# Order of SyncE's transfers in a fused attention and mixture kernel: swaps before loads, zero tiles and token stores moved to later steps

## The diff under test

Inside a step head 0's swap of the high part is issued first, then q's loads, then its swap of the low part, then k's loads. The token store beside expert 1's weights is left out of those steps. The five later steps zero 3, 3, 3, 3 and 5 tiles instead of 4 each and store tokens from tile 0 on, instead of tile 4 on. The last zeros are 11 tiles instead of 8 and are issued after the last load of v instead of before it; then 7 tiles of tokens are stored, not 3.

```diff
-        REST_TILES = 4
-        LAST_TILES = SLOT_TILES - REST_TILES * (PAIRS - 3 - 2 * KD)
+        REST_TILES, UNLOADED_TILES = 3, 5
+        LAST_TILES = SLOT_TILES - REST_TILES * (PAIRS - 4 - 2 * KD) - UNLOADED_TILES
...
-            def swap(n, par, h):
+            def swap_high(n, par, h):
 
                 sp.wait_ge(hi_done, 2 * n - 1 + h)
                 sp.dma_start(columns(other(h), n, LOW_AT[h], S).bitcast(F32), high(n, h)[:, 0:S].bitcast(F32)
                              ).then_inc(swapped[par][h], 16)
+
+            def swap_low(n, par, h):
+
                 sp.wait_ge(lo_done, 2 * n - 1 + h)
                 sp.dma_start(columns(other(h), n, HIGH_AT[h], 2 * S).bitcast(F32), low(n, h).bitcast(F32)
                              ).then_inc(swapped[par][h], 16)
 
+            def swap(n, par, h):
+                swap_high(n, par, h)
+                swap_low(n, par, h)
+
             def load_step(n, par, more=True):
+                swap_high(n + 1, 1 - par, 0)
                 if more:
                     sp.wait_ge(qk_tr, QC * n + QC)
-                    load_qk(n + 3, 1 - par)
-                swap(n + 1, 1 - par, 0)
+                    load_half(n + 3, 0, 1 - par)
+                swap_low(n + 1, 1 - par, 0)
+                if more:
+                    load_half(n + 3, 1, 1 - par)
                 sp.wait_ge(pv_done, 2 * n)
                 load_v(n)
                 swap(n + 1, 1 - par, 1)
...
             def weights_step(m, e, odd):
                 load_step(m + KD * e, odd)
-                if e:
-                    save_tile(m - 1)
...
-                zero_tiles((n - 2 * KD - 1) * REST_TILES, REST_TILES)
-                save_tile(n - KD - 1)
+                zero_tiles((n - 2 * KD - 1) * REST_TILES, REST_TILES if more else UNLOADED_TILES)
+                save_tile(n - 2 * KD - 1)
...
-            zero_tiles(SLOT_TILES - LAST_TILES, LAST_TILES)
             sp.wait_ge(pv_done, 2 * (PAIRS - 1))
             load_v(PAIRS - 1)
+            zero_tiles(SLOT_TILES - LAST_TILES, LAST_TILES)
             sp.dma_start(alpha_sb[:], ...).then_inc(alpha_loaded, 16)
-            for t in range(PAIRS - KD - 3, (B - 1) * FULL):
+            for t in range(PAIRS - 2 * KD - 3, (B - 1) * FULL):
                 save_tile(t)
```

## What the kernel has to compute

```python
# q, k, v: (B=4, H=8, S=576, D=64), float32
mask = block_i >= block_j                      # blocks of 64 positions
scores = np.where(mask, q @ k.T / 8, -1e9)
attn = softmax(scores)                         # with 1e-9 in the denominator
x = (attn @ v).transpose(0, 2, 1, 3).reshape(2304, 512)

# tokens with x @ w_skip > 0 go to their best of 8 experts (F = 1024)
h = np.maximum(xc[mask] @ w1[e], 0.0)
y[mask] = gate_w[mask, None] * (h @ w2[e])
out[do_compute] = xc + y                       # the others keep x

# dense part, F = 2048
h = x @ w_in
g = np.maximum(h, 0.0) + alpha * np.minimum(h, 0.0)
return g @ w_out
```

## Where the time went without the edit

| what | before |
|---|---|
| median of 3 runs | 849.57 us |
| profiled execution, its time and its span | 852.48 us, 850.6 us |
| TensorE matmul busy | 803.5 us (94%) |
| chain that ended last, TensorE's share | 81% |
| TensorE waiting for a swap, to 215 us | 4.7 us in 3 waits, longest 2.7 us |
| such waits after 100 us | 2.0 us in 2 waits |
| SyncE's six issues of q and k in one step | 128.24 us to 132.60 us |
| last x_all store issued, first gather issued | 228.91 us, 235.92 us |
| mean DMA rate, 87 to 140 us, and 202 to 224 us | 229 GB/s, 216 GB/s |

### Its profile

One profiled execution on the slowest core, in us unless ns is written; L12 is line 12 of the kernel. 1 busy time (PEld: TensorE's weight loads), 2 busy tenths in 40 slices (PEclk: granted clock), 3 DMA queues, 4 the chain that ended last, 5 costly groups with the idle time before them and its releaser, 6 DMA issues.

```text
span 850.6 us, 15177 instructions
## 1 busy us (share of the span) xinstructions
PE 803.5 (94%) x5137; PEld 703.3 (83%) x5138; DVE 444.4 (52%) x934; ACT 257.0 (30%) x621; POOL 258.1 (30%) x191
## 2 busy tenths in 40 slices
PE   6899999999579999999679999999999999999997
PEld 5687787877469898999569899989999999999996
DVE  4678776878854344234644644444444434444432
ACT  5465564665422313233311121112112112112111
POOL 6777767674010151005278810010001001000000
PEclk9999999999779999999969999999999999999999
DMA  6899999987429656168433120001002002001001
GB/s 158 198 230 210 246 207 252 245 204 222 116 72 324 207 199 234 37 200 318 149 104 106 50 75 0 0 18 56 0 0 74 0 0 74 0 0 37 1 1 37
DMA packets 94474, 99.16 MB, mean 117 GB/s; under 512 B 63984, under 2 KB 65136, under 8 KB 93936
## 3 DMA queue, kind: packets, MB, share of 16 engines
q1 hardware_dynamic: 85792, 70.89, 30.9%
q0 software_dynamic: 4208, 14.95, 6.0%
q10 hardware_dynamic: 4448, 13.01, 4.2%
HBM read 64.78 MB, written 20.19 MB: 100 GB/s over the span
## 4 chain that ended last, share of the span: by engine, by line
PE 81%; SPq 7%; DVE 4%; DMA 4%; issue 2%; ACT 1%; POOL 0%; DVEq 0%; POOLq 0%
PE bank L988 24%; PE bank L999 23%; PE bank L938 9%; PE bank L952 8%; PE bank L808 4%; PE bank L819 3%; PE bank L796 3%; PE bank L843 2%; SPq L428 2%; DMA w_sb<-in_moe_w_dram 2%; SPq L431 2%; PE bank L789 1%; PE bank L762 1%; DMA qk_t<-qk_t 1%; PE bank L976 1%
## 5 line engine op out<-in xcount | busy, mean ns | idle before, releaser
L1520 DVE TENSOR_SCALAR g_sb<-bank,alpha_sb 128x384 f32<-128x384 f32 x96 | 59.3, 618 | 216.8 <-PE bank L988 216.6
L1179 ACT CAST g_hi<-g_sb 128x384 fp32r<-128x384 f32 x96 | 49.4, 514 | 322.2 <-DVE g_sb L1522 322.2
L988 PE MATMUL bank<-u_hi,wi_hi 128*128 128x384 f32 x384 | 130.5, 340 | 1.4 <-DVE u_lo L1493 1.4
L988 PE MATMUL bank<-u_hi,wi_lo 128*128 128x384 f32 x384 | 130.5, 340 | 0.0
L988 PE MATMUL bank<-u_lo,wi_hi 128*128 128x384 f32 x384 | 130.0, 339 | 0.0
L999 PE MATMUL bank<-wo_lo,g_hi 128*128 128x512 f32 x285 | 112.6, 395 | 0.0
L999 PE MATMUL bank<-wo_hi,g_hi 128*128 128x512 f32 x285 | 111.6, 392 | 0.8 <-DVE g_lo L1526 0.8
L999 PE MATMUL bank<-wo_hi,g_lo 128*128 128x512 f32 x285 | 112.3, 394 | 0.0
L1067 ACT ACTIVATE p_sb<-bank,neg_max 128x128 f32<-128x128 f32 (+2 forms) x144 | 79.4, 552 | 70.1 <-DVE neg_max L1219 66.7
L938 PEld LDWEIGHTS bank<-rows_t,w_sb 128*128 128x128 f32 x832 | 96.4, 195 | 2.6 <-DVE rows_t L1437 1.5
L938 PE MATMUL bank<-rows_t,w_sb 128*128 128x128 f32 x832 | 96.7, 278 | 1.1 <-DVE rows_t L1437 1.1
(11 more groups left out here) (176 smaller groups left out, 1207.7 us busy)
## 6 DMA issues: line engine op xcount, KB each, us to landing
w_sb<-in_moe_w_dram ACTq DMA_DIRECT2D x6, 2048.0 KB, 7.9
w_sb<-in_moe_w_dram SPq DMA_DIRECT2D x6, 2048.0 KB, 10.4
qk_t<-qk_t SPq DMA_DIRECT2D x30, 288.0 KB, 3.7
w_sb<-in_moe_w_dram SPq DMA_DIRECT2D x16, 512.0 KB, 5.2
y_slots<-zeros SPq DMA_DIRECT2D x5, 1024.0 KB, 5.6
qk_t<-qk_t SPq DMA_DIRECT2D x34, 144.0 KB, 2.7
v_nat<-in_v_dram SPq DMA_DIRECT2D x32, 128.0 KB, 2.6
y_out<-in_moe_w_out_dram POOLq DMA_DIRECT2D x16, 256.0 KB, 2.9
```

What stands on the lines that cost most here:

```text
L988: last = pe.matmul(dst, w[:, j, P * f:P * f + P], u[:, j, :], start=z == 0, stop=z == len(terms) - 1)
L1520: dve.tensor_scalar(g, a, 0.0, alpha_sb[:, f:f + 1], ALU.min, ALU.mult).then_inc(neg_done, 1)
```

## Forecast, written ahead of the run

The prediction took TensorE to bound the attention stage, losing time there to late swaps. From 849.6 us it took 3.3 us of gain and added 0.3 us for the longer tail: 846.6 us, range 844.6 to 850.2 us.

## On the chip

Change in run time: -0.46%.

| | before | after |
|---|---|---|
| median of 19 runs each | 850.83 us (847.73 to 856.54) | 847.90 us (845.68 to 849.73) |
| ratio, 95% interval | 1 | 0.9954 (0.9940 to 0.9967) |
| profiled execution, its span | 850.6 us | 843.8 us |
| first to last routing projection, attention's steps | 184.8 us | 180.8 us |
| first gather of token rows | 235.92 us | 231.58 us |

The kernel is 0.46% faster, by the ratio some 3.9 us (2.9 us between the medians). A second profile of each has the first gather at 233.37 and 231.84 us, the stretch to the dense part at 198.8 and 196.9 us, and spans of 849.1 and 845.1 us. So the gather gained 1.5 to 4.3 us, and the expert stage, which the change does not touch, 1.9 to 2.4 us more. The executions of the first pair took 852.48 and 845.68 us, 6.8 us apart; those of the second took 850.97 and 847.00 us, which is nearer to the medians.

A forecast was written before the change was run, and what follows sets the result against it.

The forecast's parts named there:

- TensorE sets the time in attention and loses it to late swaps: Attention stage: TensorE is the limit at 12.54 us per pair of heads; late swaps cost at most some 3.7 us.
- Head 0's swap is late since it stands behind six loads, so the new order brings it in: Attention steps: swap issued at 133.34 us, needed near 137.5; order plus one store less brings it 1.5 to 3 us earlier.
- The token store beside the second expert's weights: Attention steps with those weights: one 256 KB store less helps bring the swap in, within the 3.3 us gain, not priced separately.
- The zero tiles: End of attention: eleven instead of eight after the last load of v, taking near 12 us instead of 8.5; no gain counted.
- The longer tail fits into the slack: End of attention: more zeros and stores land near 232 to 235 us, gather at 235.92; slack about suffices, 0.3 us taken off.
- the way to a slower kernel that was named: Backlog holds last store 4 to 5 us past 235.92 us, late swap only shifts: 851.5 us; slower by over 0.2%: 0.11.

## Review

### Why the prediction was right in its number, and wrong in its cause

The prediction was 846.6 us from 849.6 us, 0.35% faster, with most of the chance on faster; measured were 847.90 us and 0.46%. The main cause of the gain is the smallest part of the change: the four token stores of 256 KB that no longer stand beside the second expert's weights. With these stores alone moved the kernel took 847.80 us against 850.73 us before. The new order, which the prediction took for the cause, gained nothing. Point by point:

**TensorE sets the time in attention and loses it to late swaps: right, but priced from one execution.** It priced them at 3.7 us at most, 3.3 us expected. The time from the first to the last routing projection, one of which closes each step, shows what they cost: in the profile that the prediction had read it fell from 184.8 to 180.8 us, by 4.0 us, and in a second pair of profiles from 181.5 to 180.8 us, by 0.7 us. The second pair is nearer to the medians. So the term fits the execution that it was read from, and is too large for the other.

**Head 0's swap is late since it stands behind six loads, so the new order brings it in: this step failed.** With the new order alone the kernel took 855.72 us against 850.73 us before, a ratio of 1.0042, and TensorE still waited 3.27 us for three late swaps. Everything but the new order gave 847.45 us, the same as the whole change. The prediction read the place in SyncE's queue as the cause. It did not ask why SyncE was behind. With the order alone the small v load took up to 1.66 us to issue instead of 0.67 us, and a step took up to 15.06 us where TensorE wants 12.54. What is first in a step that begins late is late as well. On the other half of the way, from issue to landing, the swaps were slower too: from 100 to 139 us one took 6.1 us in the median with the order alone, and 3.3 us in the changed kernel. The Trainium skill has in "DMA: Bandwidth & Descriptors", section "Queues, rings and completion order", that each DMA engine consumes the descriptors of a ring in their order. By that a swap would also wait on each engine for what SyncE issued before it; no run here shows this by itself.

**The token store beside the second expert's weights was named as a second help, without a price of its own: it is the main cause.** With only these four stores moved the kernel took 847.80 us, a ratio of 0.9950 (0.9931 to 0.9969), the whole gain. With a store of 256 KB put back in each of the four steps of the changed kernel it took 854.50 us, with three late swaps. The prediction counted it as 256 KB less in a step and expected the swap 1.5 to 3 us earlier by order and store together; it was issued 4.2 us earlier, at 129.12 us instead of 133.34 us. With it the share of the DMA engines' time between 87 and 140 us fell from 1.04 to 0.86 in the changed kernel, and to 0.91 with the stores moved alone. The mechanism stays open: the share alone does not decide, for four stores of 16 KB brought it to 1.08 and no swap was late. (The 16 KB stores were tried only with the new order.)

**The zero tiles: rightly given no gain.** Moved alone they gave a ratio of 1.0005.

**The longer tail fits into the slack: right.** It put the landing of the last stores at 232 to 235 us; the gather, which needs them, started at 231.58 us and still waits for the list of tokens. Eleven further tiles of zeros delayed the last store's issue by 9.76 us and the gather by 7.83 us, so about 1.9 us are left. The 0.3 us taken off for it were not needed, and the way to a slower kernel that was named, a gather held by the stores, began only beyond that.

**Not foreseen: the expert stage gained as well.** The prediction had no term for it. From the first gather to the dense part the kernel took 198.2 and 198.8 us before and 195.8 and 196.9 us after. The first w2 (expert weights) that SyncE reloads landed in 13.5 and 13.2 us before and in 10.3 us after, and in the first pair TensorE's wait of 1.89 us soon after it was gone. Four stores of only 16 KB, put back in those steps, left attention as fast (first gather at 231.59 us) and brought the time back to 851.87 us; with SyncE's wait but no store it was 847.02 us. So this gain too belongs to the stores, and as no swap was late with 16 KB and the time was all the same that of before, it may well be the larger part. It also shows over all executions: 30 of 90 executions of the kernel before had a mean granted clock of 0.972 or less and took 854.4 us in the median against 850.2 us of the others, and of the changed kernel's 20 none had. How transfers at 85 to 125 us make a reload at 255 us slower was not found.

So that the sum came out near is partly luck. The gain of the late swaps was put down mainly to the order, while the moved stores brought it, and it was one of two: by the two pairs of profiles 0.7 to 4.0 us in attention's steps and 1.9 to 2.4 us in the expert stage.

### What to carry to other kernels

When a transfer lands late, look at how long the issues before it take and at the load on the DMA engines before its place in the queue. Here, at a share of 1.04 to 1.08, reordering left the late swaps (and the kernel 0.42% slower), and taking one movable transfer out of the loaded steps removed them. The share is a hint and no threshold: with small stores it was 1.08 too, and no swap was late. Reordering paid at this kernel's start, at a share of 0.78, where the gather came 2.1 us earlier. Take a second profile before pricing a wait: the late swaps cost 4.0 us in one execution and 0.7 us in another. And test each part of a change alone: here one of three parts was all of it.

### What the runs showed of the hardware that was not expected

- A store of 16 KB in each of four steps of 12.54 us raised the share of DMA time between 87 and 140 us from 0.86 to 1.08, at 225 instead of 229 GB/s, and the swaps' median time to landing between 100 and 139 us from 3.3 to 4.7 us. The share does not follow the bytes alone, and no swap was late. With SyncE's wait for the rows but no store it stayed at 0.86.
- The same small stores, and the large ones, go with a reload of 2 MB some 130 us later taking 13.2 to 15.3 us, instead of 9.6 to 10.3 us (once 12.7 us). The cause stays open.
- Idle time of TensorE alone did not decide the granted clock. In the expert stage, from 262 to 300 us, it idled 3.34 us with the 16 KB stores and the clock of the stretch was 0.91 of 2.4 GHz; it idled 3.23 us with the zero tiles alone moved, in two waits of 1.35 and 1.89 us at the same place, and the clock was 1.00. With 1.9 us idle it was 1.00 in the kernel before and 0.96 with 256 KB put back.
- With 11 further zero tiles, which held the gather back to 239.41 us, all 12 executions had a mean granted clock of 0.969 to 0.972; of the changed kernel's 20 executions none was under 0.973.
